# End of the last attention pair: order of the value run, the slot transposes, the copies and the routing chain

**Profile.** One profiled execution on the slowest core, in us unless ns is written; L12 is line 12 of the kernel. 1 busy time (PEld: TensorE's weight loads), 2 busy tenths in 40 slices (PEclk: granted clock), 3 DMA queues, 4 the chain that ended last, 5 costly groups with the idle time before them and its releaser, 6 DMA issues.

```text
span 462.8 us, 8580 instructions
## 1 busy us (share of the span) xinstructions
PE 444.4 (96%) x2876; PEld 346.2 (75%) x2877; DVE 331.2 (72%) x691; ACT 267.3 (58%) x556; POOL 78.9 (17%) x93
## 2 busy tenths in 40 slices
PE   5898999999999999999999998999999999999995
PEld 2566676776776777777766576999999999989894
DVE  4986878788778777788786762985858585858551
ACT  4875766667567566666687423773737373737340
POOL 8400202003002020030046251001010101010101
PEclk9999999999999999999999999999999999999999
DMA  7676487666956799729761438467574758484300
GB/s 137 139 147 153 97 176 230 134 153 192 200 158 169 158 249 296 201 79 203 232 240 54 182 140 264 158 216 272 170 275 165 275 153 294 142 299 136 126 1 32
DMA packets 58548, 82.10 MB, mean 177 GB/s; under 512 B 29350, under 2 KB 32406, under 8 KB 58520
## 3 DMA queue, kind: packets, MB, share of 16 engines
q1 hardware_dynamic: 54424, 75.03, 57.0%
q0 software_dynamic: 2240, 6.31, 3.5%
q10 hardware_dynamic: 1856, 0.40, 0.4%
HBM read 47.24 MB, written 17.08 MB: 139 GB/s over the span
## 4 chain that ended last, share of the span: by engine, by line
PE 85%; DVE 4%; DMA 3%; SPq 3%; ACT 1%; issue 1%; POOL 1%; POOLq 0%; ACTq 0%
PE score_ps L1382 17%; PE score_ps L1396 17%; PE score_ps L1155 14%; PE pv_ps L1183 14%; PE pT_ps L1168 13%; SPq L279 2%; PE prep_ps L1097 2%; PE score_ps L1312 1%; PE prep_ps L1200 1%; PE pT_ps L1368 1%; PE score_ps L1334 1%; PE prep_ps L1201 1%; PE prep_ps L1118 1%; SPq L283 1%; DVE split L747 1%
## 5 line engine op out<-in xcount | busy, mean ns | idle before, releaser
L780 DVE TENSOR_REDUCE one_negmax<-score_ps 128x1 f32<-128x768 f32 x96 | 91.1, 948 | 18.8 <-PE score_ps L1155 18.7
L550 ACT ACTIVATE probs<-score_ps,exp_coef 128x768 f32<-128x768 f32 x96 | 95.4, 993 | 3.9 <-DVE exp_coef L783 2.7
L562 ACT ACTIVATE probsT<-pT_ps 128x384 f32<-128x384 f32 x96 | 47.3, 492 | 76.6 <-PE pT_ps L1168 76.5
L1168 PEld LDWEIGHTS pT_ps<-ident,probs 128*128 128x128 f32 x576 | 64.8, 140 | 30.5 <-issue 19.1
L1168 PE MATMUL pT_ps<-ident,probs 128*128 128x128 f32 x576 | 81.2, 277 | 1.2 <-DVE probsT L793 1.1
L1183 PE MATMUL pv_ps<-probsT,v_in 128*64 128x384 f32 x384 | 72.6, 499 | 0.4 <-ACT xT_half L570 0.4
L793 DVE COPY probsT<-pT_ps 128x384 f32<-128x384 f32 x96 | 53.2, 554 | 23.4 <-PE pT_ps L1168 22.7
L1155 PE MATMUL score_ps<-hi_mask 128*128 128x384 f32 x192 | 57.6, 381 | 3.0 <-DMA hi_mask<-mask_rows 1.1
L439 POOL TENSOR_TENSOR whole<-split 128x384 f32<-128x384 f32 x28 | 28.0, 999 | 166.2 <-DVE split L747 166.2
L686 ACT ACTIVATE w_hi<-w_raw 128x512 fp32r<-128x512 f32 x56 | 35.1, 627 | 30.9 <-PE score_ps L1396 30.1
L1155 PE MATMUL score_ps<-lo_hi 128*128 128x384 f32 x192 | 49.4, 338 | 0.0
(11 more groups left out here) (175 smaller groups left out, 691.1 us busy)
## 6 DMA issues: line engine op xcount, KB each, us to landing
w_raw<-in_moe_w SPq DMA_DIRECT2D x16, 2048.0 KB, 8.6
lo_hi<-split SPq DMA_DIRECT2D x29, 384.0 KB, 6.8
dispatch<-zero_row SPq DMA_DIRECT2D x6, 1028.0 KB, 6.2
hi_mask<-split SPq DMA_DIRECT2D x14, 384.0 KB, 6.8
slots<-dispatch SPq DMA_DIRECT2D x7, 514.0 KB, 3.8
q_in<-in_q SPq DMA_DIRECT2D x32, 96.0 KB, 3.2
v_in<-in_v SPq DMA_DIRECT2D x8, 384.0 KB, 3.5
out_moe<-zero_row SPq DMA_DIRECT2D x6, 512.0 KB, 6.7
```

The lines of the kernel that those rows point to most:

```text
L550: act.activation(probs[:, t % NP, :].rearrange("p (a c) -> p a c", a=2), score_ps[t % 2][:, :, 0:HALF], ACT.Exp, bias=exp_coef[:, t, 1:2], ...
L562: act.activation(probsT[:, j // JH, h, JH:J, (j % JH) * P:(j % JH + 1) * P], pT_ps[1][:, 0:HALF].rearrange("p (a c) -> p a c", a=JH), ACT. ...
L780: ve.tensor_reduce(one_negmax[:, t, 1:2], score_ps[t % 2][:, :, 0:HALF], AX.XY, ALU.max, negate=True).then_inc(s.max_done, 1)
L1168: last = pe.transpose(pT_ps[bank_n][:, a * P:(a + 1) * P], probs[:, t % NP, kt * P:(kt + 1) * P], ident[:])
```

**Starting point.**

- median of 3 runs: 464.5 us (464.36 to 464.72)
- profiled execution: 464.66 us, span 462.8 us
- mean granted TensorE clock: 0.999
- PE busy: 444.4 us (96%)
- DVE busy: 331.2 us (72%)
- ACT busy: 267.3 us (58%)
- POOL busy: 78.9 us (17%)

**Reference program.**

```python
mask = q_bucket[:, :, :, None] == k_bucket[:, :, None, :]      # LSH buckets of sign bits of q @ proj, k @ proj
scores = np.where(mask, scale * np.matmul(q, k.transpose(0, 1, 3, 2)), -1e9)
scores = scores - np.max(scores, axis=-1, keepdims=True)
attn = np.exp(scores)
attn = attn / (np.sum(attn, axis=-1, keepdims=True) + 1e-09)
x = np.matmul(attn, v)                  # 2 batches, 8 heads, 768 tokens, 64 -> rows of 1536 x 512
logits = x @ w_gate                     # 8 experts; each token goes to its argmax, in order of arrival
# disp[e, slot] = x[token] for the first `capacity` tokens of expert e
h = np.maximum(np.einsum('ecd,edf->ecf', disp, w1), 0.0)        # 512 -> 1024
y = np.einsum('ecf,efd->ecd', h, w2)                            # 1024 -> 512
out[token] = gate_w[token] * y[expert, slot]
```

**Change tried.** On TensorE the last two key tiles of the first half's values of pair 7 are run before the transposes of tile 10 instead of behind them, and the transposes of the first slots stand behind tile 10's instead of ahead of them. ScalarE copies that half's values out before the last two pT1 copies instead of behind them. VectorE does both last pT0 copies before the low part of the slots, and it has `last_parts`, the sums and only one low part of w2 ahead of `last_tail(0)`; three low parts stand between the two tails and four, instead of three, behind the wait for the scatters' issue. No operation is added or removed.

```diff
--- before.py
+++ after.py
@@ -647,10 +647,10 @@
                 act.activation(h_hi[:, half * KC:(half + 1) * KC, st * P:(st + 1) * P],
                                pT_ps[half].rearrange("p (c m) -> p c m", c=KC), ACT.Copy).then_inc(s.h_hi_ready, KC // ST)
 
+            xT_copy(PAIRS - 1, 0)
             pT1_copy(PAIRS - 1, TILES - 2, True)
             first_slots_high(0)
             pT1_copy(PAIRS - 1, TILES - 1, True)
-            xT_copy(PAIRS - 1, 0)
             for c in range(TILES - FT, FT):
                 first_w2_high(c)
             gate_exps(2 * B - 2)
@@ -994,20 +994,21 @@
                                  ALU.subtract).then_inc(s.h_lo_ready, KC // ST)
 
             pT0_copy(PAIRS - 1, TILES - 2, True)
+            pT0_copy(PAIRS - 1, TILES - 1, True)
             first_slots_low(0)
-            pT0_copy(PAIRS - 1, TILES - 1, True)
+            last_parts()
             sums(PAIRS - 1, 1)
-            for c in range(5):
+            first_w2_low(0)
+            last_tail(0)
+            for c in range(1, 4):
                 first_w2_low(c)
-            last_parts()
-            last_tail(0)
             last_tail(1)
             totals()
             for half in range(2):
                 first_h_low(0, half)
 
             ve.wait_ge(s.rows_issued, 1)
-            for c in range(5, FT):
+            for c in range(4, FT):
                 first_w2_low(c)
 
             def scale_first():
@@ -1336,9 +1337,9 @@
                 if f1 == FT:
                     last.then_inc(s.y_ready, 1)
 
+            value_run(PAIRS - 1, 0, 2 * NR, 1, True)
+            transpose_probs(PAIRS - 1, TILES - 2, True)
             first_slots_T(0)
-            transpose_probs(PAIRS - 1, TILES - 2, True)
-            value_run(PAIRS - 1, 0, 2 * NR, 1, True)
             transpose_probs(PAIRS - 1, TILES - 1, True)
             first_part(0, 0, 3)
             for kt in range(J):
```

**After the run.** Change in run time: -0.25%.

The changed kernel takes 463.5 us (median of 20 runs, 463.23 to 465.24) against 464.64 us of the kernel before, measured beside it (median of 20 runs): a ratio of 0.9975 with a 95% interval of 0.9965 to 0.9984, about 1.1 us less (0.74 to 1.63 us by the interval). The forecast was 463.2 us. The profiled execution has a span of 461.8 us against 462.8.

The account below looks back on a forecast made before the run. The prediction took a latency chain through VectorE's routings, GpSimd's scatters and the load of slots 128 to 255 as the bound; the second routing starting at 265.3 instead of 266.63 gave 464.5 - 1.3 = 463.2 us, range 462.5 to 464.2.

Parts of the forecast that it names:

- The bound: Batch 1's routing stage: a latency chain, VectorE's two routings, GpSimd's scatters, load of slots 128 to 255, binds, not matmul throughput.
- TensorE's three waits: On TensorE, waits of 0.99, 0.35 and 0.44 us go, so the second half's gates come 1.8 us earlier, near 264.8.
- The first routing: On VectorE, four low parts of w2 (0.61 us each) leave the path ahead; it starts near 259.5 instead of 262.07.
- Given back: On VectorE, three low parts (1.8 us) between the routings: the second starts at 265.3 instead of 266.63, 1.3 us earlier.
- The term that was mis-sized: On VectorE, the first routing's duration: 3.96 us as before, ending at 263.5.
- The end: Each microsecond off the start of the second half's routing comes off the kernel's end, as later experts follow that load.
- The time: Whole kernel: 464.5 - 1.3 = 463.2 us; chances 0.72 faster, 0.22 within 0.2%, 0.06 slower.
- The way to the other side: Earlier first scatters meet w1's 2 MB load; late fourth low part delays TensorE's second product: about 465.6 us; slower: chance 0.06.

**Why the prediction was right, but for the size of one term.**

The main cause of the gain: the routing of the second half of batch 1 on VectorE, from which the last scatters, the load of slots 128 to 255 and all later experts follow, starts about 0.9 us earlier. It does so because four of the five low parts of w2, which nobody wanted yet, no longer stand ahead of the first half's routing, and because TensorE's tail and gates come early enough to use that. Counted from a point ahead of the change the start went from 14.43 to 13.55 us, the transposes of those slots from 27.13 to 26.15, and the kernel's last operation from 207.18 to 206.21. The median time went from 464.64 to 463.5 us (ratio 0.9975, interval 0.9965 to 0.9984).

- **The bound.** The forecast took a chain of latencies to set the end here: VectorE's two routings, GpSimd's scatters, the load of the slots. Right: with the three low parts of w2 moved from between the routings to behind the totals, which takes no work away, the second routing started 0.93 us earlier, the slots and the last operation came 0.80 us earlier, and the kernel took 463.03 us against 464.34 of before (ratio 0.9962, 0.995 to 0.9974). This is shown in the traces; the times of this kernel and of the changed one overlap in their intervals.
- **TensorE's three waits.** TensorE waited 0.99 us ahead of the slot transposes, 0.35 ahead of the second half's values and 0.44 ahead of the positions (the small matmuls that give each token its place at its expert). All three were to go, and they went; the first half's positions start 1.76 us earlier in the trace (262.23 against 263.99), near the 1.78 us of the sum.
- **The first routing.** It was forecast at 259.5 us and started at 259.61, where it had been at 262.07. VectorE had four of five low parts (0.61 us each) less ahead of it, and the tail on TensorE came 1.3 us earlier. The forecast had VectorE's own list set this start; in the trace VectorE was done at 259.43 and waited 0.17 us for the tail, which was nearly as late. Both parts were needed: with only TensorE's and ScalarE's new order TensorE waited 1.17 us for VectorE's choice and the kernel took 464.14 us against 464.34 (ratio 0.9995, 0.9987 to 1.0004); with only VectorE's new order VectorE waited 0.48 us for the tail, ran the three low parts while the gates lay ready, and the kernel took 465.1 us (ratio 1.0013, 1.0 to 1.0026). Neither part alone shows a gain that can be told from none; it is there only with both.
- **Given back.** Of the 2.5 us that the first routing won, three low parts between the routings were to take back 1.8 us, less the 0.61 us that VectorE had waited there before. They took 1.72 us from the end of the first routing to the start of the second, and the gates had then been ready for 0.96 us. Right.
- **The term that was mis-sized.** The first routing was taken to last 3.96 us, as before. It lasted 4.5 us (259.61 to 264.11), because VectorE waited 0.58 us for TensorE's positions: TensorE had become 1.8 us earlier, but VectorE 2.5 us, so that a wait that did not exist before appeared on the other side. By the record the last of these matmuls ended only 0.12 us after VectorE was free; the other 0.46 us lie between that recorded end and VectorE's start. Before the change that gap was covered by VectorE's other work. With the two waits ahead of VectorE's operation swapped, 0.12 us of it went; 0.33 us stayed, and why is open. With the positions put ahead of key tile 4's values instead of tile 5's that wait vanished, the second routing started 0.44 us earlier, and the kernel took 462.99 us against 464.34 of before. The sum as measured is 2.53 - 0.54 - (1.72 - 0.61) = 0.88 us, where the forecast had 1.3.
- **The end.** The start of the second half's routing gained 0.88 us, the slots' transposes 0.98 and the kernel's last operation 0.97, so the forecast's rule that the start comes off the end one for one held within 0.1 us. That it held so closely is in part luck: the landing of the last scatter was 3.10 us before and 3.12 after, but between 2.73 and 2.97 us in five kernels with other orders. The slots' load took 2.76 and 2.69 us.
- **The time.** The forecast gain of 1.3 us and the 0.88 us of the traces both lie within the measured 0.74 to 1.63 us. So the time, 463.5 us against the forecast 463.2, does not show the mis-sized term; the traces do.
- **The way to the other side.** The forecast's rival was that the earlier first scatters run into the load of w1 and that the fourth late low part of w2 holds up TensorE's second product; its 465.6 us came without a sum. Neither showed: the second half's first scatter started 0.27 us after its rows were ready, before and after, and TensorE's second product took 6.09 us in both traces and ended 0.82 us before the slots' transposes began.

**What to carry to other kernels.**

When two engines hand work to each other in turns, a reordering on one shows its gain only once the other's order allows it, and the time of each part alone says little about both together. Redo the whole ladder of hand-overs with the new times: the engine that moved further will meet new waits on the one that moved less, and a term that "stays as before" is only safe where its slack is larger than the difference of the two moves. Work that nobody wants yet (here low parts of weights) has its place where the engine waits anyway or behind the last link of the chain, not between two links. And where a step outside the change differs from trace to trace (here the landing, by up to 0.4 us), a gain of that size is read at the step that was changed, not at the end.

**What the runs showed of the hardware.**

- In the changed kernel VectorE's pos_e, the first operation of the routing that reads the positions, started 0.46 us after the recorded end of the last of eight small bfloat16 matmuls that make them, whereas last_part, the routing's first operation, released by small float32 matmuls, started 0.04 us after theirs (259.57 to 259.61 us). With the two waits ahead of pos_e swapped 0.33 us stayed. The Trainium skill, Perfetto Trace Analysis, section "Tensor Engine Instruction (MATMUL, LD_WEIGHTS)", says that a matmul's recorded end is computed from its size and an SBUF delay, and that its semaphore is updated only after the written bytes are acknowledged. That allows for such a gap, but the 0.04 us beside it does not show why these matmuls have it, and no run here separates the two.
- The first of GpSimd's scatters took 1.18 us in the changed kernel, where it lay beside VectorE's low parts of w2, and 0.98 us in the kernel before, where it did not. It took 1.18 us in all four kernels with low parts between the routings and 0.98 to 0.99 us in the three without. The Trainium skill, SBUF — State Buffer, section "Who interferes with whom", says that VectorE's tensor_tensor with both inputs in SBUF contends with GpSimd's reads. The 0.20 us agree with that in direction; in the changed kernel they cost nothing, since GpSimd was idle for 1.94 us before the next half's scatters. Before and after:

```profile
266.30 0.98 POOL L448 DMA_INDIRECT dispatch<-x_tok,row_u  x1 [8.90 <-DVE row_u L890]
264.38 1.18 POOL L448 DMA_INDIRECT dispatch<-x_tok,row_u  x1 [6.89 <-DVE row_u L890]
```
